# The first four tiles of the last stage's pair products formed in halves, one copy moved from VectorE to ScalarE, and two splits moved into the G stage

## What was changed

Tiles 0 to 3 of `qq` are formed in halves on VectorE, and TensorE takes them so. The copy of b's second part (tiles 4 to 11) moves from VectorE, where it stood in tile 2, to ScalarE, ahead of its `q_tail` copies, with a semaphore of its own. The splits of the products of units 0 and 1 move from behind the 12 tiles to ahead of `q_tail` 5 and 7 on ScalarE, and behind tiles 7 and 9 on VectorE.

```diff
+        SPLIT_AT = (5, 7)
+        HALVED = 4
@@ ScalarE
             s.activation(lgT[:, NQ - 1], back_bank(NT - 1, 1)[:, 0:P], ACT.Copy).then_inc(ccl_kept, 1)
+            act.wait_ge(pe_bT, 2)
+            src = A0[:, F2G - P:2 * (F2G - P)].rearrange("p (t i) -> p t i", i=NS)
+            s.activation(bT[:, 4:, 0:NS], src, ACT.Copy)
+            s.activation(bT[:, 4:, NS:DBL], src[:, :, 0:HALF], ACT.Copy).then_inc(bT_late, 1)
             for t in range(F2 // P):
+                if t in SPLIT_AT:
+                    split_products(0, SPLIT_AT.index(t))
                 act.wait_ge(q_done, t + 1)
                 s.activation(q_tail[:, t], qq[:, t % QB, NPAIR:], ACT.Copy).then_inc(q_tail_done, 1)
...
             act.wait_ge(rscale_done, 4)
-            split_products(0, 0)
-            split_products(0, 1)
             upper_g()
@@ VectorE
-            multiply_pairs(0, 0, FIRST_D).then_inc(q1_done, 1)
...
-            for t in range(1, F2 // P):
-                if t == 4:
-                    dve.wait_ge(bT_done, 2)
-                multiply_pairs(t).then_inc(q1_done, 1)
-                multiply_mirrored(t).then_inc(q2_done, 1)
-                if t == 2:
-                    dve.wait_ge(pe_bT, 2)
-                    copy_b(slice(4, F2 // P), A0[:, F2G - P:2 * (F2G - P)])
...
+            for t in range(HALVED):
+                multiply_pairs(t, 0, FIRST_D).then_inc(q1_done, 1)
+                multiply_mirrored(t, 1, FIRST_D).then_inc(q2_done, 1)
+                dve.wait_ge(q1_done, 2 * t + 1)
+                dve.wait_ge(q2_done, 2 * t + 1)
+                add_pairs(t, 1, FIRST_D).then_inc(q_begun, 1)
+                multiply_pairs(t, FIRST_D, ND + 1).then_inc(q1_done, 1)
+                multiply_mirrored(t, FIRST_D, ND + 1).then_inc(q2_done, 1)
+                dve.wait_ge(q1_done, 2 * t + 2)
+                dve.wait_ge(q2_done, 2 * t + 2)
+                add_pairs(t, FIRST_D, ND + 1).then_inc(q_done, 1)
+            for t in range(HALVED, F2 // P):
+                if t == 4:
+                    dve.wait_ge(bT_late, 1)
+                multiply_pairs(t).then_inc(q1_done, 1)
+                multiply_mirrored(t).then_inc(q2_done, 1)
+                dve.wait_ge(q1_done, t + HALVED + 1)
+                dve.wait_ge(q2_done, t + HALVED + 1)
+                add_pairs(t).then_inc(q_done, 1)
+                if t - 2 in SPLIT_AT:
+                    split_products(0, SPLIT_AT.index(t - 2))
...
-            for b in range(2):
-                split_products(0, b)
             lower_g()
@@ TensorE
-                if t == 0:
-                    pe.wait_ge(q_begun, 1)
+                if t < HALVED:
+                    pe.wait_ge(q_begun, t + 1)
                 else:
                     pe.wait_ge(q_done, t + 1)
...
-                    if t == 0 and m == GT * FIRST_D // ND:
-                        pe.wait_ge(q_done, 1)
+                    if t < HALVED and m == GT * FIRST_D // ND:
+                        pe.wait_ge(q_done, t + 1)
```

More of the change, by code:

```diff
@@ L292, in decay_attention_into_two_moe_layers @@
         bT_done = sem("bT_done")
+        bT_late = sem("bT_late")
         q1_done = sem("q1_done")
@@ L745, in _, with split_products @@
             s.activation(lgT[:, NQ - 1], back_bank(NT - 1, 1)[:, 0:P], ACT.Copy).then_inc(ccl_kept, 1)
+            act.wait_ge(pe_bT, 2)
+            src = A0[:, F2G - P:2 * (F2G - P)].rearrange("p (t i) -> p t i", i=NS)
+            s.activation(bT[:, 4:, 0:NS], src, ACT.Copy)
+            s.activation(bT[:, 4:, NS:DBL], src[:, :, 0:HALF], ACT.Copy).then_inc(bT_late, 1)
+            def split_products(q, b):
+                n = q * 2 * B + b
+                if b >= CB or not isinstance(q, int) or q > 0:
+                    act.wait_ge(pe_out, n - CB + 1)
+                src = (ccT_b if b % B == B - 1 else ccT_a[:, :, b % B])[:, bass.ds(2 * q + b // B, 1)]
+                s.activation(c_hi[:, b % CB].rearrange("p a t -> p (a t)").unsqueeze(1), src, ACT.Copy).then_inc(c_hi_done, 1)
+                if b % B == 0:
+                    s.activation(cl[:, b // B], lgT[:, bass.ds(2 * q + b // B, 1), :].to_broadcast([P, 2, P]), ACT.Copy).then_inc(cl_hi_done, 1)
             for t in range(F2 // P):
+                if t in SPLIT_AT:
+                    split_products(0, SPLIT_AT.index(t))
                 act.wait_ge(q_done, t + 1)
@@ L763, in upper_g @@
                     s.activation(g_hi[:, GT + i], gl_hi.bitcast(F32), ACT.Copy, scale=pairsel[:, i:i + 1]).then_inc(g_hi_done, 1)
[L765 to L774, removed]
             def scale_out(q, b):
@@ L974, in _ @@
             ve.tensor_copy(wab[:, 1, P:F2G], A0[:, 0:F2G - P]).then_inc(b_kept, 1)
[L976 to L979, removed]
             def multiply_pairs(t, d0=0, d1=ND + 1):
@@ L997, in _ @@
             dve.wait_ge(pe_bT, 1)
-            copy_b(slice(0, 4), KB[:, 0:P])
+            b_first = KB[:, 0:P].rearrange("p (t i) -> p t i", i=NS)
+            ve.tensor_copy(bT[:, 0:4, 0:NS], b_first)
+            ve.tensor_copy(bT[:, 0:4, NS:DBL], b_first[:, :, 0:HALF]).then_inc(bT_done, 1)
             dve.wait_ge(bT_done, 1)
             dve.wait_ge(aT_done, 1)
-            multiply_pairs(0, 0, FIRST_D).then_inc(q1_done, 1)
[L1003 to L1011, removed]
-            for t in range(1, F2 // P):
-                if t == 4:
-                    dve.wait_ge(bT_done, 2)
-                multiply_pairs(t).then_inc(q1_done, 1)
-                multiply_mirrored(t).then_inc(q2_done, 1)
-                if t == 2:
-                    dve.wait_ge(pe_bT, 2)
-                    copy_b(slice(4, F2 // P), A0[:, F2G - P:2 * (F2G - P)])
[L1020 to L1034, removed]
             def split_products(q, b):
@@ L1050, in split_products, with lower_g @@
                                          cl[own, b // B, unit % 2].bitcast(F32).unsqueeze(1), ALU.subtract).then_inc(cl_lo_done, 1)
-            for b in range(2):
-                split_products(0, b)
+            for t in range(HALVED):
[19 more added lines that the diff above has]
+                    split_products(0, SPLIT_AT.index(t - 2))
+            def lower_g():
+                for t in range(GT):
+                    dve.wait_ge(g_hi_done, t + 1)
+                    ve.tensor_tensor(g_lo[:, t], bank[t][:, 0:DM], g_hi[:, t].bitcast(F32), ALU.subtract).then_inc(g_lo_done, 1)
+                dve.wait_ge(g_hi_done, GT + 1)
+                link(ve.tensor_tensor(gl_lo, bank[GT + 1][:, 0:DM], gl_hi.bitcast(F32), ALU.subtract))
+                for b in range(B):
+                    dve.wait_ge(g_hi_done, GT + b // 2 + 2)
+                    ve.scalar_tensor_tensor(g_lo[:, GT + b], gl_lo, rowsel[:, 2 * b + 1:2 * b + 2], g_hi[:, GT + b // 2].bitcast(F32),
+                                            ALU.mult, ALU.add).then_inc(g_lo_done, 1)
             lower_g()
@@ L1426, in _ @@
                     if t % 4 == 3:
-                        pe.wait_ge(bT_done, 2)
+                        pe.wait_ge(bT_late, 1)
                         g_tail(t - 3)
```

## What the kernel has to compute

```python
x = attention(r, k, v, w, u)            # (3072, 384), decaying state, all tokens
# first layer: 8 experts over 32 slots
logits = x @ phi                         # (3072, 32)
slot_out = experts(softmax(logits, 0).T @ x)    # (32, 384)
x = softmax(logits, 1) @ slot_out        # (3072, 384)
# second layer
return ((x @ w_a) * (x @ w_b)) @ w_out   # w_a, w_b: 384x1536, w_out: 1536x384
```

## The kernel as it stood

| what | value |
|---|---|
| time, median of 3 runs | 271.59 us (271.22 to 272.26) |
| time of the profiled execution | 273.47 us |
| its span | 271.8 us |
| TensorE busy | 250.1 us (92%) |
| VectorE busy | 157.1 us (58%) |
| ScalarE busy | 137.9 us (51%) |
| share of the chain of waits that is TensorE, VectorE, ScalarE | 80%, 5%, 4% |
| granted TensorE clock, mean | 1.0 |

### Its profile

One profiled execution on the slowest core, in us unless ns is written; L12 is line 12 of the kernel. 1 busy time (PEld: TensorE's weight loads), 2 busy tenths in 40 slices (PEclk: granted clock), 3 DMA queues, 4 the chain that ended last, 5 costly groups with the idle time before them and its releaser, 6 DMA issues.

```text
span 271.8 us, 12998 instructions
## 1 busy us (share of the span) xinstructions
PE 250.1 (92%) x5427; PEld 194.8 (72%) x5427; DVE 157.1 (58%) x357; ACT 137.9 (51%) x334; POOL 112.0 (41%) x132
## 2 busy tenths in 40 slices
PE   5957679999999999989999998989999899999995
PEld 4746468888888888875555564545555599999994
DVE  2344557897879878684325253399762974434420
ACT  4645558888878888765322231221011855545531
POOL 4855446786868767640979785000000000000000
PEclk9999999999999999999999999999999999999999
DMA  6937528899999999979979999300000022222222
GB/s 205 386 104 202 156 73 272 291 301 361 319 301 316 353 324 339 388 242 392 353 249 378 382 416 407 148 0 0 0 4 0 0 88 90 87 89 87 87 87 87
DMA packets 28491, 56.83 MB, mean 209 GB/s; under 512 B 3120, under 2 KB 22192, under 8 KB 28464
## 3 DMA queue, kind: packets, MB, share of 16 engines
q1 hardware_dynamic: 28464, 56.49, 59.3%
HBM read 51.76 MB, written 4.72 MB: 208 GB/s over the span
## 4 chain that ended last, share of the span: by engine, by line
PE 80%; issue 5%; DVE 5%; POOL 4%; ACT 4%; DMA 1%; POOLq 0%; DVEq 0%; ACTq 0%
PE bank L1067 21%; PE xp L1067 17%; PE cum L1067 15%; PE sc L1067 11%; PE bank L1143 5%; POOL kk L529 4%; PE bank L1180 3%; ACT e_neg L597 2%; PE bank L1309 2%; PE xp L1112 1%; PE xp L1309 1%; DMA w_in<-in_w_dram 1%; PE sc L1344 1%; DVE g_lo L1027 1%; DVE qq L994 1%
## 5 line engine op out<-in xcount | busy, mean ns | idle before, releaser
L529 POOL TENSOR_TENSOR kk<-rk_in,e_neg 128x512 f32<-128x512 f32 x24 | 28.4, 1182 | 35.0 <-ACT e_neg L597 35.0
L1067 PE MATMUL bank<-g_hi,c_hi 128*128 128x384 f32 x96 | 32.1, 335 | 0.8 <-DVE g_lo L1027 0.8
L1067 PE MATMUL bank<-g_lo,c_hi 128*128 128x384 f32 x96 | 32.1, 334 | 0.0
L1067 PE MATMUL bank<-g_hi,c_lo 128*128 128x384 f32 x96 | 32.1, 334 | 0.0
L535 POOL TENSOR_TENSOR rkT<-rk_in 128x512 f32<-128x512 f32 x24 | 30.7, 1281 | 0.0
L573 POOL TENSOR_TENSOR cc<-c_row 128x512 f32<-128x512 f32 x24 | 27.5, 1144 | 5.2 <-PE bank L1309 4.0
L783 ACT ACTIVATE o_sb<-bank,row_scale 128x384 f32<-128x384 f32 x24 | 14.0, 582 | 27.5 <-PE bank L1067 27.5
L1043 DVE TENSOR_TENSOR c_lo<-ccT_a,c_hi 128x512 fp32r<-128x512 f32 x18 | 12.4, 692 | 19.8 <-ACT c_hi L771 19.6
L542 POOL TENSOR_TENSOR z<-v_in,bon 128x384 f32<-128x384 f32 x24 | 20.1, 836 | 6.5 <-issue 4.6
L597 ACT ACTIVATE e_neg<-cum 128x520 f32<-128x520 f32 x24 | 14.5, 603 | 15.7 <-PE cum L1067 15.7
L1067 PE MATMUL cum<-mask,lnw 64*64 64x65 f32 x768 | 17.8, 230 | 3.4 <-issue 2.9
(11 more groups left out here) (192 smaller groups left out, 577.0 us busy)
## 6 DMA issues: line engine op xcount, KB each, us to landing
rk_in<-in_rk_dram SPq DMA_DIRECT2D x60, 128.0 KB, 4.2
w_early<-in_moe_w_dram SPq DMA_DIRECT2D x12, 512.0 KB, 5.7
w_early<-in_moe_w_dram SPq DMA_DIRECT2D x8, 768.0 KB, 7.1
w_late<-in_moe_w_dram SPq DMA_DIRECT2D x4, 1536.0 KB, 9.7
w_early<-in_moe_w_dram SPq DMA_DIRECT2D x4, 1536.0 KB, 9.0
w_in<-in_w_dram SPq DMA_DIRECT2D x24, 192.0 KB, 5.1
v_in<-in_v_dram SPq DMA_DIRECT2D x24, 192.0 KB, 4.6
out_dram<-o_sb SPq DMA_DIRECT2D x24, 192.0 KB, 1.9
```

Source lines behind the costliest of these rows:

```text
L529: g.tensor_tensor(by_chunk(kk[:, n % 2]), by_chunk(rk_in[:, n % RKB, 1]), dec, ALU.mult).then_inc(kk_done, 1)
L1067: return t_.matmul(o, lhsT, rhs, start=start, stop=stop, skip_group_check=True)
```

## Timing with the edit

Change in run time: -0.65%.

| | before | after |
|---|---|---|
| time, median (15 runs each, same chip) | 272.22 us | 270.21 us |
| ratio, with 95% interval | | 0.9935 (0.9914 to 0.9957) |
| time of the profiled execution | 273.47 us | 268.96 us |
| its span | 271.8 us | 267.2 us |

The ratio is 1.8 us of 272.2, between 1.2 and 2.3 us. So the difference has to be cut by stage before it is read.

A forecast was written before the change was run, and what follows sets the result against it. TensorE was taken to bound this stretch except at two places, the start and end of G; gains of 0.7 and 1.15 us sum to 1.85 us, 271.6 - 1.85 = 269.7 us, range 269.0 to 270.5.

The forecast's parts named there:

- Start of G: TensorE at tiles 0 and 1: taking tile 1 in halves removes its wait for the whole tile, gain 0.7 us.
- VectorE keeps ahead although it executes more instructions: In G's halved tiles, each later half takes VectorE 1.2 to 1.3 us and stays some 0.3 us ahead of TensorE.
- The danger named: Start of G: twice the instructions put VectorE behind, first gain lost; 270.4 us, within 0.5% (chance of within 0.5%: 0.16).
- End of G: TensorE's waits of 0.84 and 0.41 us: splits done earlier in VectorE's idle time gain 1.15 us.
- Room for the splits inside G: Splits in G on VectorE, 1.9 and 0.7 us against buffers two tiles ahead, cost nothing.
- The copy of b's second part on ScalarE costs nothing: Copy on ScalarE takes about 0.8 us, is next needed 7 us later, and costs nothing.
- the end of the path to the last pairs: End of G: chain through ScalarE and VectorE ready by 214.9, TensorE at the last pairs at 215.2 us.

## Looking back

### Why the prediction was right, and where it was loose

The kernel's time fell by a factor of 0.9935 (0.9914 to 0.9957), to 270.21 from 272.22 us. The forecast was 269.7 us from 271.6, a factor of 0.9930, and came from two separate gains. **The main cause is as forecast: TensorE bounds this stretch and stood idle at two places in it, 0.52 us at the start of G and 0.84 and 0.41 us at its end, and these waits were closed.** From the first tile of G to the last scaling of the output it takes 89.25 us instead of 91.25 us, in one execution each. The forecast gain is 1.85 us; the times show 1.8 us (1.2 to 2.3), the two traces 2.0 us. That the time lies 0.5 us above the forecast comes from where it started: the kernel before had a median of 271.6 us over its first 3 executions and of 272.2 us over 15.

- **Start of G, forecast 0.7 us, measured 0.76 us.** TensorE had to wait for the whole of tile 1, of the 12 tiles of pair products that VectorE feeds it, while it could have begun with half. With tiles 1 to 3 halved as well, tile 1 starts 2.65 us after tile 0 instead of 3.33. With the halves alone (splits put back behind the tiles) tile 0 to tile 11 took 31.29 us against 32.05, the stretch behind was as long as before, and the time was 0.9953 (0.9927 to 0.9980) of that before.
- **VectorE keeps ahead although it executes more instructions: held.** The danger named was that it would fall behind. A whole tile costs it about 2.05 us, a halved one 2.43 us (175.97 to 178.40), because every instruction has a fixed part: an add of 512 columns took 0.69 us, of 224 and 288 columns 0.39 and 0.46 us, together 0.85. The Trainium skill (VectorE: DVE Perf Modes, "The TRN2 errata") gives (N + 151)/0.96 ns for an fp32 `tensor_tensor` add of N columns; an estimate from it for these three is 691, 391 and 457 ns, and the trace agrees. 2.43 us is still below the 2.58 us that TensorE needs for a tile, so the lead grew, from 0.37 us at the first half of tile 1 to 0.65 us at the second half of tile 3 (183.35 against 184.00).
- **End of G, forecast 1.15 us, measured 1.13 us, and 0.1 us more behind it.** The splits of units 0 and 1 (the output's products divided into high and low parts) stood ahead of the low parts of G on VectorE. They could start only when ScalarE had made their high parts, and that stood behind a copy which ScalarE could begin only at 209.61, at the end of G. So they kept VectorE from 210.65 to 213.25, and only then came the first low part of G, 1.0 us after the first two high parts of G were ready (212.21). With the early splits alone (tiles 1 to 3 whole) the start of tile 11 to the matmul of the last pairs took 5.75 us instead of 6.88. With the halves and the early splits left out, and one split more put ahead of the low parts, it took 7.49 us, 0.61 us longer for an instruction that occupies VectorE for 0.60 us. Each of these stretches is read from one execution; of the early splits alone the time (0.9979, 0.9942 to 1.0015) does not show the gain by itself.
- **Room for the splits inside G: held.** VectorE had idled there, since it waited for TensorE to free a buffer. The first split delays the multiply of tile 8 by 2.0 us (forecast 1.9 us), set against the trace with the halves alone, and that tile was done at 195.85, 1.6 us before TensorE took it at 197.47.
- **The copy of b's second part on ScalarE costs nothing: held, and by itself it brings nothing.** It took ScalarE 0.56 us (174.78 to 175.34), forecast 0.8 us. With it alone all stretches had the lengths of before, and the time was 1.0029 (0.9992 to 1.0067) of that before. Whether the halves need it was not tested: on VectorE it took 0.54 us within tile 2, and the halves of that tile were ready only 0.5 us ahead of TensorE, so an estimate is that it would have used up this lead.
- **The step that was loose: the end of the path to the last pairs.** The path through ScalarE and VectorE to the low part of G for the last 32 pairs was forecast to end 0.3 us ahead of TensorE. The low part for these pairs was done at about 211.76 (begun at 211.13, and 0.63 us long, as the first of these four was in the chain of the kernel before), and TensorE took it at 211.94: 0.2 us. And the sum left out that a matmul behind a wait is longer by itself, 0.44 us against 0.33: the next one starts 0.28 us after it instead of 0.17, which is the further 0.1 us.

How the gain showed was not foreseen. In the traces the spans are 4.6 us apart, but 2.53 us of that lie before tile 0, in stretches that the change leaves alone. A rival was that the new program's layout made it start G earlier every time. The times speak against it: 2.53 us on top of the 2.00 would be 4.5 us, and their interval ends at 2.3 us. The two traced executions were unlike ones, 1.25 us above the median of the one kernel and 1.25 us below that of the other, which is 2.5 us together. And with the copy alone tile 0 started at 175.89 in the trace, 1.5 us earlier than in the kernel before, and its time was not lower: its interval is 0.2 us faster to 1.8 us slower. An effect of the layout of up to 0.3 us is not excluded.

### What to carry to other kernels

Where a bound engine starts on a stage that another one feeds, feed it in halves until the feeder is ahead, as long as a unit made in halves still takes the feeder less time than the bound engine needs for it. On an engine that executes in order, look at what stands ahead of the instruction that everyone waits for: work whose inputs exist long before belongs into that engine's earlier idle time. Both are worth about the holes in the bound engine's row, here 1.77 us of idle time (0.52, 0.84 and 0.41) and 2.00 us gained, and not the time that other engines hold on the chain of waits, here 6.75 us at the end of G. So add up the holes, and compare traces between fixed points inside the kernel, not by their spans.

### What the runs showed that was not expected

The stretch ahead of G differs from trace to trace, and the changed stretches do not. Tile 0 started at 177.43, 174.90, 175.94, 176.02, 175.89 and 175.15 us in the six traces, while the 31.3 or 32.05 us from tile 0 to tile 11 and the 52.2 or 52.3 us from the last pairs to the last scaling repeated within 0.02 us among kernels alike there. In all six the time of the execution less the start of the last scaling is 4.8 us. If that holds in the executions that were not traced, an estimate of where G starts in the median one is 272.22 - 91.25 - 4.8 = 176.2 us for the kernel before and 270.21 - 89.25 - 4.8 = 176.2 us for the changed one: the same. No program was traced twice, so that it is the execution and not the program that varies is an inference from this and from the times of the kernel before, 270.19 to 274.28 us in 35 executions.

Between the first two traces, the difference is in pauses of TensorE in the first 37 us, which the chain of waits gives as "issue" (no wait that the profile shows); the granted clock was 1.00 there in both. The pauses, start and length in us:

| | first | second | third | fourth | fifth | sixth |
|---|---|---|---|---|---|---|
| before, start | 13.54 | 17.63 | 21.88 | 26.24 | 30.68 | 35.57 |
| before, length | 1.56 | 1.49 | 0.94 | 1.37 | 2.04 | 1.59 |
| after, start | 13.48 | 17.12 | 21.29 | 25.37 | 29.28 | 33.05 |
| after, length | 1.10 | 1.41 | 0.66 | 0.83 | 0.94 | 1.59 |

Together they are 8.99 and 6.53 us, 2.46 us of the 2.53 us. The first lies shortly after TensorE's loop over the attention's blocks begins. What they wait for was not tested. The Trainium skill (Runtime: NRT & Kernel Launch, "Instruction fetch mechanics") says that a taken branch to a target outside the two pages at hand costs a fetch by DMA before execution goes on; no run here shows whether that is what these pauses are.
